# Routing steps placed in the wait for the cosine, token ids summed in one column set, and the first expert's first matrix loaded and split in the dense layer

### What does this kernel compute?

```python
# after attention: x is [2304, 512]
h = x @ w_in                      # [2304, 2048]
x = (h * np.cos(h)) @ w_out       # [2304, 512]
logits = x @ w_gate               # [2304, 8]
expert_idx = np.argmax(logits, axis=1)
probs = np.exp(logits - logits.max(-1, keepdims=True))
probs /= probs.sum(-1, keepdims=True) + 1e-09
for e in range(8):
    mask = expert_idx == e
    y = np.maximum(x[mask] @ w1[e], 0.0) @ w2[e]
    out[mask] = probs[mask, e][:, None] * y
```

### What does the change do?

The routing steps of a chunk are issued ahead of the product `chunk_times` rather than behind it, in eight parts at chunks 7, 8 and 10 to 15 rather than in six at 6, 8 and 10 to 13. The tile number that goes into the id columns is counted in units of 128 (BT is 384), so that the two matmul operands, position and tile number, are added into the same 144 columns of PSUM by six matmuls rather than into 288 columns by three. The first expert's pieces 0 to 3 (its first matrix) are loaded first; `RAW_SLOT` gives each piece the place in the raw buffer from which it can be loaded at that time. ScalarE splits these four after its last cosine; VectorE splits three of them before it waits for the last accumulation and the fourth between two copies. VectorE's other four stand two before and two behind the low part of the first tile's x. In each expert tile ScalarE takes the exponentials of the gate after the copy of the turned hidden columns.

```diff
-ROUTE_AT = (6, 8, 10, 11, 12, 13)
+ROUTE_AT = (7, 8, 10, 11, 12, 13, 14, 15)
+RANK_AT = 8
+PLACE_AT = 15
+RAW_SLOT = (0, 3, 5, 7, 1, 2, 4, 6)
...
-        ps_id = bank[7][:, 0:2 * COLS]
+        ps_id = bank[7][:, 0:COLS]
...
                 sp.wait_ge(xs_lo, KC * BLOCKS)
                 sp.wait_ge(h_done, FC * (BLOCKS - 1))
-                for n in (0, 3, 5, 7):
+                for n in range(KC):
                     load(n)
                 sp.wait_ge(h_done, FC * BLOCKS)
-                for n in (1, 2, 4, 6):
+                for n in range(KC, PIECES_E):
                     load(n)
...
-                    pool.iota(tile_no[:, :], pattern=[[1, TT]], base=1, channel_multiplier=0,
+                    pool.iota(tile_no[:, :], pattern=[[P, TT]], base=P, channel_multiplier=0,
...
             ff_block(BLOCKS - 1, 1, True)
 
+            def split_e(e, par, n):
+
+                act.wait_ge(rawe_in[n], 16 * (e + 1))
+                hi, _, src = piece_e(par, n)
+                act.activation(hi, src, ACT.Copy).then_inc(ehi_done, 1)
+
+            act.wait_ge(h_done, FC * BLOCKS)
+            for n in range(KC):
+                split_e(0, 0, n)
+
             act.wait_ge(acc_done, FC * BLOCKS)
             act.wait_ge(x2_stored, 16 * TT * (BLOCKS - 1))
             act.wait_ge(x2T_done, TT * (BLOCKS - 1))
...
             act.activation(last_T[1][:, :, :], ps_last_T[1][:, :].rearrange("p (c n) -> p c n", c=KC), ACT.Copy)\
                 .then_inc(last_T_act, 1)
 
-            def split_e(e, par, n):
-
-                act.wait_ge(rawe_in[n], 16 * (e + 1))
-                hi, _, src = piece_e(par, n)
-                act.activation(hi, src, ACT.Copy).then_inc(ehi_done, 1)
-
-            for n in range(PIECES_E):
+            for n in range(KC, PIECES_E):
                 split_e(0, 0, n)
 
             def xg_copy(g):
...
                 act.activation(xg_hi[:, :, :], ps_xT[:, :].rearrange("p (c n) -> p c n", c=KC), ACT.Copy)\
                     .then_inc(xg_hi_done, 1)
 
+            def share(g):
+
                 at_least(act, share_read, g)
                 act.activation(shares[:, :], x_g[:, DM:ROW], ACT.Exp).then_inc(share_done, 1)
 
             xg_copy(0)
+            share(0)
 
             def tile(g, pieces):
 
...
                 relu(1)
                 xg_copy(g + 1)
                 hT_high(1)
+                share(g + 1)
                 for n in pieces[1:]:
                     split_e(*n)
 
...
                 def per_tile(t):
                     return t.unsqueeze(2).broadcast_to([P, TT, E])
 
+                wide = [P, TT, COLS]
                 if part == 0:
                     dve.wait_ge(logits_done, TT * (j + 1))
                     dve.wait_ge(route_const, 1)
                     then(1, dve.tensor_reduce(top[:, :], ps_logits, AX_X, ALU.max))
                     then(2, dve.tensor_tensor(onehot[:, :, :], ps_logits, per_tile(top[:, :]), ALU.is_equal))
+                    then(3, dve.tensor_tensor(onehot[:, :, :], onehot[:, :, :],
+                                              iota_e[:, :].unsqueeze(1).broadcast_to([P, TT, E]), ALU.mult))
+                if part == 1:
+                    then(4, dve.tensor_reduce(first[:, :], onehot[:, :, :], AX_X, ALU.max))
 
                     dve.wait_ge(below_free, j + 1)
                     dve.tensor_tensor(below[:, :, :], ps_logits, per_tile(top[:, :]), ALU.subtract)\
                         .then_inc(below_done, 1)
-                if part == 1:
-                    then(3, dve.tensor_tensor(onehot[:, :, :], onehot[:, :, :],
-                                              iota_e[:, :].unsqueeze(1).broadcast_to([P, TT, E]), ALU.mult))
-                    then(4, dve.tensor_reduce(first[:, :], onehot[:, :, :], AX_X, ALU.max))
                     dve.tensor_tensor(onehot_b[:, :, :], onehot[:, :, :], per_tile(first[:, :]), ALU.is_equal)\
                         .then_inc(oh_ready, 1)
                 if part == 2:
...
                     then(9, dve.tensor_scalar(slot_a[:, :], slot_i[:, :], 7, None, ALU.logical_shift_right))
                     then(10, dve.tensor_scalar(slot_b[:, :], slot_i[:, :], P - 1, None, ALU.bitwise_and))
                 if part == 4:
-                    then(11, dve.tensor_tensor(is_a[:, :, :], iota_b[:, :].unsqueeze(1).broadcast_to([P, TT, COLS]),
-                                               slot_a[:, :].unsqueeze(2).broadcast_to([P, TT, COLS]), ALU.is_equal))
+                    then(11, dve.tensor_tensor(is_a[:, :, :], iota_b[:, :].unsqueeze(1).broadcast_to(wide),
+                                               slot_a[:, :].unsqueeze(2).broadcast_to(wide), ALU.is_equal))
+                if part == 5:
                     dve.tensor_tensor(is_b[:, :, :], iota_b[:, 0:P].unsqueeze(1).broadcast_to([P, TT, P]),
                                       slot_b[:, :].unsqueeze(2).broadcast_to([P, TT, P]), ALU.is_equal)\
                         .then_inc(cols_ready, 1)
-                if part == 5:
-                    wide = [P, TT, COLS]
+                if part == 6:
                     dve.tensor_tensor(cols[:, :, 0, :], is_a[:, :, :], iota_p[:, 0:1].unsqueeze(2).broadcast_to(wide),
                                       ALU.mult).then_inc(cols_ready, 1)
                     dve.tensor_tensor(cols[:, :, 1, :], is_a[:, :, :], tile_no[:, :].unsqueeze(2).broadcast_to(wide),
                                       ALU.mult).then_inc(cols_ready, 1)
+                if part == 7:
                     dve.wait_ge(cols_ready, 3 * (j + 1))
-                    then(12, dve.tensor_scalar(tile_no[:, :], tile_no[:, :], float(TT), None, ALU.add))
+                    then(12, dve.tensor_scalar(tile_no[:, :], tile_no[:, :], float(BT), None, ALU.add))
 
             def first_chunks():
                 dve.sem_inc(rank_out, 1)
...
                         split_x(j + 1, 1 - par, SPLIT_AT.index(f))
                     if isinstance(j, int) and j == 0 and f % 2 == 0 and f // 2 < PIECES_FF - PIECES_EARLY:
                         split_ff(PIECES_EARLY + f // 2)
+                    if f in ROUTE_AT and not (isinstance(j, int) and j == 0):
+                        route(j - 1, ROUTE_AT.index(f))
                     chunk_times(n, f % 2)
-                    if not (isinstance(j, int) and j == 0):
-                        if 3 <= f < 3 + TT:
-                            x2T_copy(TT * (j - 1) + f - 3)
-                        if f in ROUTE_AT:
-                            route(j - 1, ROUTE_AT.index(f))
+                    if 3 <= f < 3 + TT and not (isinstance(j, int) and j == 0):
+                        x2T_copy(TT * (j - 1) + f - 3)
             first_chunks()
             ff_block(0, 0, False)
             with dve.Fori(0, BLOCKS // 2 - 1) as jj:
...
                 done[0] += 1
                 dve.wait_ge(rt_end, done[0])
 
+            for n in range(KC - 1):
+                split_e(0, 0, n)
             dve.wait_ge(acc_done, FC * BLOCKS)
             dve.wait_ge(x2_stored, 16 * TT * (BLOCKS - 1))
             dve.tensor_copy(x2[1][:, :], ps_acc[1][:, :]).then_inc(acc_out_dve, 1)
...
                 dve.wait_ge(x2T_done, TT * (BLOCKS - 1) + t + 1)
                 dve.tensor_copy(last_T[t][:, :, :], ps_last_T[t][:, :].rearrange("p (c n) -> p c n", c=KC))\
                     .then_inc(last_T_dve, 1)
-            for part in range(6):
+                if t == 0:
+                    split_e(0, 0, KC - 1)
+            for part in range(len(ROUTE_AT)):
                 route(BLOCKS - 1, part)
 
             then(dve.scalar_tensor_tensor(out=count_i[:, :], in0=next_e[:, :], scalar=float(P - 1), in1=start_e[:, :],
...
             then(dve.tensor_scalar(count_s[:, :], count_i[:, :], 7, None, ALU.logical_shift_right))
 
             dve.wait_ge(ids_done, BLOCKS)
-            then(dve.tensor_copy(id_f[:, :, :], ps_id.rearrange("p (c n) -> p c n", c=2)))
-            then(dve.scalar_tensor_tensor(out=id_t[:, :], in0=id_f[:, 1, :], scalar=float(P), in1=id_f[:, 0, :],
-                                          op0=ALU.mult, op1=ALU.add))
-            dve.tensor_scalar(id_g[:, 0:COLS], id_t[:, :], -float(P), 0.0, ALU.add, ALU.max).then_inc(ids_ready, 1)
-
-            then(dve.tensor_scalar(gone[:, :], id_f[:, 1, :], 0.0, float(NOBODY + P), ALU.is_equal, ALU.mult))
-            then(dve.scalar_tensor_tensor(out=id_s[:, :], in0=id_t[:, :], scalar=-float(P), in1=gone[:, :],
+            dve.tensor_scalar(id_g[:, 0:COLS], ps_id, -float(P), 0.0, ALU.add, ALU.max).then_inc(ids_ready, 1)
+
+            then(dve.tensor_scalar(gone[:, :], ps_id, 0.0, float(NOBODY + P), ALU.is_equal, ALU.mult))
+            then(dve.scalar_tensor_tensor(out=id_s[:, :], in0=ps_id, scalar=-float(P), in1=gone[:, :],
                                           op0=ALU.add, op1=ALU.add))
             then(dve.tensor_scalar(tiles_f[:, :], count_s[:, :], 1.0, None, ALU.max))
             then(dve.tensor_copy(n_tiles[:, :], tiles_f[:, :]))
...
```

(29 more changed lines are left out.)

### What did one profiled run look like?

One profiled execution on the slowest core, in us unless ns is written; L12 is line 12 of the kernel. 1 busy time (PEld: TensorE's weight loads), 2 busy tenths in 40 slices (PEclk: granted clock), 3 DMA queues, 4 the chain that ended last, 5 costly groups with the idle time before them and its releaser, 6 DMA issues.

```text
span 912.9 us, 16970 instructions
## 1 busy us (share of the span) xinstructions
PE 832.2 (91%) x5839; PEld 704.9 (77%) x5840; DVE 567.6 (62%) x984; ACT 397.1 (43%) x708; POOL 337.2 (37%) x446
## 2 busy tenths in 40 slices
PE   6779878999998998999999899846999999999996
PEld 4667657898987987897898798635888888888784
DVE  3998887876567567656656755756562645626621
ACT  4777765544333432433433333244452543525521
POOL 6888884433333333333333333311122222122221
PEclk9987999999999999999999999976999999999998
DMA  9999950100000000000000002126543615436101
GB/s 202 210 200 207 187 123 25 70 24 35 1 2 1 35 2 1 34 1 0 34 0 1 0 36 94 71 69 229 198 143 121 219 63 195 148 112 219 41 32 43
DMA packets 91426, 78.21 MB, mean 86 GB/s; under 512 B 66414, under 2 KB 71022, under 8 KB 91376
## 3 DMA queue, kind: packets, MB, share of 16 engines
q1 hardware_dynamic: 83184, 57.74, 23.7%
q0 software_dynamic: 3680, 11.11, 3.6%
q10 hardware_dynamic: 4512, 8.68, 3.0%
HBM read 68.01 MB, written 10.56 MB: 86 GB/s over the span
## 4 chain that ended last, share of the span: by engine, by line
PE 62%; DVE 24%; issue 6%; ACT 5%; DMA 1%; DVEq 0%; POOL 0%; SPq 0%; POOLq 0%
PE psum L1376 17%; PE psum L1521 10%; PE psum L1504 9%; PE psum L1361 6%; PE psum L1363 6%; PE psum L1362 5%; DVE w L1124 4%; DVE turns L1019 2%; PE psum L1513 2%; ACT angle L814 2%; DVE angle L1024 2%; DVE angle L1021 1%; ACT angle L812 1%; DVE sum_l L961 1%; PE psum L1394 1%
## 5 line engine op out<-in xcount | busy, mean ns | idle before, releaser
L1376 PE MATMUL psum<-w_out,g_hi 128*128 128x512 f32 x576 | 183.3, 399 | 2.9 <-POOL g_lo L628 2.9
L812 ACT ACTIVATE angle<-angle 128x384 f32<-128x384 f32 x96 | 50.5, 526 | 261.2 <-DVE angle L1024 261.2
L626 POOL TENSOR_SCALAR g_hi<-turns 128x384 fp32r<-128x384 f32 x96 | 51.4, 535 | 288.5 <-DVE turns L1029 284.9
L1361 PE MATMUL psum<-x_hi,w_in 128*128 128x384 f32 x384 | 135.3, 352 | 16.6 <-DVE turns L1029 14.9
L1363 PE MATMUL psum<-x_hi,w_in 128*128 128x384 f32 x384 | 130.0, 339 | 0.0
L1362 PE MATMUL psum<-x_lo,w_in 128*128 (+1 forms) x384 | 128.6, 335 | 0.0
L1376 PEld LDWEIGHTS psum<-w_out,g_hi 128*128 128x128 f32 x576 | 107.1, 189 | 22.5 <-POOL g_lo L628 4.1
L1029 DVE TENSOR_TENSOR turns<-angle,psum 128x384 f32<-128x384 f32 x96 | 53.2, 555 | 107.6 <-ACT angle L814 107.1
L1504 PE MATMUL psum<-w,xg_hi 128*128 128x512 f32 x352 | 113.2, 403 | 6.8 <-DVE xg_lo L1180 6.8
L1521 PE MATMUL psum<-w,hT_hi 128*128 128x512 f32 x352 | 113.1, 403 | 2.2 <-DVE hT_lo L1201 2.2
L1376 PE MATMUL psum<-w_out,g_lo 128*128 128x512 f32 x288 | 114.4, 397 | 0.0
(11 more groups left out here) (169 smaller groups left out, 1379.9 us busy)
## 6 DMA issues: line engine op xcount, KB each, us to landing
raw_e<-in_moe_w_dram SPq DMA_DIRECT2D x64, 512.0 KB, 5.9
q_nat<-in_q_dram SPq DMA_DIRECT2D x32, 144.0 KB, 4.3
v_grp<-in_v_dram SPq DMA_DIRECT2D x16, 288.0 KB
x_rows<-x SPq DMA_DIRECT2D x18, 256.0 KB, 2.2
v_win<-in_v_dram SPq DMA_DIRECT2D x64, 70.0 KB
k_nat<-in_k_dram SPq DMA_DIRECT2D x30, 144.0 KB, 4.4
raw<-in_moe_w_in_dram ACTq DMA_DIRECT2D x8, 512.0 KB, 6.1
raw<-in_moe_w_out_dram ACTq DMA_DIRECT2D x8, 512.0 KB, 3.4
```

The source lines that it names most:

```text
L626: pool.tensor_scalar(g_hi[r][:, :], turns[r][:, :], 1.0, 1.0, ALU.mult, ALU.mult).then_inc(ghi_done, 1)
L812: act.activation(angle[r][:, :], angle[r][:, :], ACT.Abs).then_inc(act_step, 1)
L1361: pe.matmul(ps_h[r][:, 0:BT], w_in[:, 0, k, cut], hi, start=k == 0, stop=False)
L1376: ins = pe.matmul(ps_acc[t][:, :], g[r][:, cut], w_out[:, f, a, :], start=f == 0 and g is g_hi and a == 0, stop=f == FC - 1 and g is g_lo)
```

### What were the times without the change?

| what | value |
|---|---|
| median of 3 runs | 915.82 us (911.76 to 917.16) |
| the profiled execution: time, span | 914.54 us, 912.9 us |
| busy share: TensorE, VectorE, ScalarE, GpSimd | 91%, 62%, 43%, 37% |
| TensorE busy in 250 to 330 us (dense layer), granted clock | 76.92 of 80 us, 1.00 |
| from one chunk's accumulation to the next on TensorE | 4.20 us (522.47 to 526.67 us) |
| TensorE busy in 590 to 625 us (end of the dense layer, routing), granted clock | 13.54 of 35 us, 0.68 |
| TensorE busy in 625 to 912 us (experts), granted clock | 276.84 of 287 us, 0.98 |

### What was predicted before the run?

It took TensorE as the dense layer's limit, busy 77 of 80 us, waiting mostly for VectorE's product. Gains of 12 + 3 + 5.5 + 0.8 - 0.8 = 20.5 us gave 895.3 us; it predicted 895.5, range 888 to 905.

### Faster or slower?

Faster: a run takes 2.7% less time than it did.

The changed kernel takes 891.2 us (median of 4 runs, 887.73 to 895.57) against 916.49 us before; the ratio is 0.9729, with a 95% interval of 0.966 to 0.9798. That is 25.3 us, 2.7%, against 20.3 us forecast.

The account below looks back on a forecast made before the run.

Parts of the forecast that it names:

- The steps now stand in that hole: Dense layer: routing steps fill VectorE's 1.24 us idle for the cosine before each product; seven of eight parts fit.
- waits for their own results: Dense layer, way to a slower kernel: steps waiting so delay products a microsecond on 40 chunks, 930 us; slower: 0.03.
- a collision of the steps in the hole with GpSimd: Dense layer, other form of the slower way: products delayed a microsecond on 40 chunks, 930 us; slower: 0.03.
- The pair of column products: Dense layer: the one part exceeding VectorE's cosine wait, by about 0.1 us, absorbed by TensorE's 4.2 us chunk.
- 12 of the 13.5 us: Dense layer: of TensorE's 13.5 us in 18 waits for VectorE's product, 12 us are removed.
- 3 us in the tail: Dense layer's tail: 3 us removed, as the last chunks' chain also starts earlier; its cold matmuls may stay cold.
- 5.5 us go: Behind the dense layer: splits no longer delay the first expert's low half of x; gather and ScalarE's copy set the start.
- 0.8 us more: Path to the gather: adding ids in one column removes a 0.46 us copy and the following sum, saving 0.8 us.
- 0.8 us back: Cost: early splits may hold VectorE's last accumulator copy, and six narrow matmuls replace three wide ones: 0.8 us lost.
- The experts' part stays as it was: Expert tiles behind the hand-over: no change in time claimed.

### Why was the prediction right, and where its terms were wrong?

The forecast was 895.5 us, in a range of 888 to 905; 891.2 us was measured, 25.3 us below the kernel before.

**The main cause.** The kernel got faster because TensorE no longer waits in the routed blocks of the dense layer for the product of h and its cosine: that gave 19.2 us of the 23.8 by which the stretches behind the first accumulation with w_out shrank. Two edits do this together: VectorE's routing steps stand in front of the product, and their timing fits TensorE's, with the rank matmuls at chunk 8 rather than 9 and the first part, which reads the logits, at chunk 7 rather than 6. With these two alone, on top of the kernel before, it took 892.1 us (ratio 0.9767), and the stretch from the first accumulation to the last w_in matmul shrank from 432.9 to 413.5 us, as in the full change (413.7 us).

**"The steps now stand in that hole" of 1.24 us of VectorE's wait for the cosine.** Right for the changed kernel, but the reason given, that each step is short enough, was not enough. A step in front of the product also puts whatever it waits for in front of the product. With the steps moved and nothing else the dense stretch shrank by 2.0 us only (time 912.3 us): in a routed block VectorE stood 2.87 us at chunk 6 for logits that TensorE computes after the accumulation of chunk 5, and 2.91 us at chunk 10 for ranks that it computes after that of chunk 9. With the ranks and first part retimed and the steps left behind the product it shrank by 11.4 us (905.5 us), with both by 19.4. The two retimings were not tried one by one. The prediction named waits for their own results as the way to a slower kernel, and did not see that the retiming was what held them off.

It also feared a collision of the steps in the hole with GpSimd. The traces show the reverse: it is behind the product, where GpSimd works on it, that steps got longer. The pair of column products, priced at 1.36 us from the kernel before, took 1.1 us in the hole, and the step on the tile number that follows took 0.17 us rather than 0.87, which ended with GpSimd's low half (510.63 to 511.88 us). VectorE's row of that step behind the product in the kernel before, then in the kernel with the two edits alone:

```profile
511.04 0.87 DVE L1086 TENSOR_SCALAR tile_no<-tile_no 128x3 f32<-128x3 f32 x1
```

```profile
487.59 0.17 DVE L1086 TENSOR_SCALAR tile_no<-tile_no 128x3 f32<-128x3 f32 x1
```

How much of the 19.2 us is this stands open, since in chunks without a step the same GpSimd work lengthens VectorE's last angle step instead (1.36 us rather than 0.56).

**"12 of the 13.5 us" of waits.** The mechanism held and the size was too small: 19.2 us between the first accumulation and the last w_in matmul. All waits in the routed blocks went, and each had cost more than its idle time. In the kernel before, one block's accumulations with w_out begin at 501.53, 506.55 and 511.9 us and at 517.7 us, 5.0, 5.4 and 5.8 us apart where 4.2 is undisturbed, so 0.8, 1.2 and 1.6 us are lost, at waits that the trace shows as 0.55, 0.83 and 1.22 us. TensorE's rows of the kernel before there (the idle time in brackets):

```profile
501.53 0.63 PE L1376 MATMUL psum<-w_out,g_hi 128*128 128x512 f32 x2
...
504.34 0.44 PE L1361 MATMUL psum<-x_hi,w_in 128*128 128x384 f32 x1 [0.55 <-DVE turns L1029]
...
506.55 0.69 PE L1376 MATMUL psum<-w_out,g_hi 128*128 128x512 f32 x2
...
509.70 0.45 PE L1361 MATMUL psum<-x_hi,w_in 128*128 128x384 f32 x1 [0.83 <-DVE turns L1029]
...
515.50 0.44 PE L1361 MATMUL psum<-x_hi,w_in 128*128 128x384 f32 x1 [1.22 <-DVE turns L1029]
...
517.72 0.63 PE L1376 MATMUL psum<-w_out,g_hi 128*128 128x512 f32 x2
```

That is some 0.3 us more for each wait; 18 waits of it are about 5 us by estimate, and with the 13.5 us they make 18.5 of the 19.2.

**"3 us in the tail"**, from the last w_in matmul to the end of the last accumulation. It was 0.7 us. The term itself was right: with the routing steps moved and retimed and nothing else, the tail fell from 11.8 to 8.7 us. The change's early splits of the first expert's weights took 2.4 us back, which the prediction did not price. They start on VectorE while GpSimd still has to write the last product's low half, which then took 1.84 us rather than 0.99; TensorE waited 2.6 us for it, and its last nine accumulation matmuls ran at a granted clock of 0.56, in 3.9 us. With the splits held until that low half was written, the wait was 1.7 us, the clock stayed at 1.00, the matmuls took 2.4 us and the tail 8.7 us rather than 11.1. The Trainium skill, "SBUF — State Buffer", section "Who interferes with whom", says that VectorE and GpSimd share one pair of SBUF ports under an exclusive lock, that a VectorE instruction with two SBUF inputs contends for it with a GpSimd instruction that reads SBUF, and that the order of issue decides who blocks. The trace agrees: the first split reads two SBUF tiles and ran from 577.29 to 578.77 us, the low half started inside it at 577.79 us and got longer. The splits paid too, 4.55 us for three against 3.50 with the low half out of the way.

**"5.5 us go" at the hand-over, "0.8 us more" from the ids, "0.8 us back".** From the end of the last accumulation to the first tile it was 6.2 us (25.9 to 19.7), against 5.5 in sum. The first term held: TensorE's wait for the first tile's low half fell from 6.8 to 1.4 us. The 0.8 us back did not come: VectorE began its copy of the last accumulator 0.03 us after the accumulation's end, and from the last column product to the first read of the ids it takes 1.06 us in both kernels. The id column did what was said: from VectorE's first read of the ids to the issue of the gather it was 2.68 us and is 1.76.

**"The experts' part stays as it was".** The first tile (from its first matmul to the second tile's) did not: 18.3 us against 15.1. TensorE reaches the second tile's rows earlier than their gather lands, and waits 2.17 us; its clock fell behind that wait to 0.57 (the wait, then the stretch behind it with its granted clock):

```profile
613.45 0.71 PE L1506 MATMUL psum<-ident,x_g 128*128 128x128 f32 x4 [2.17 <-DMA x_g<-x_rows,idx_g]
```

```profile
613.40:617.40 4.00, 3.95 (x15) 3.28 (x16) 1.13 (x2) 1.66 (x4) 0.00 (x0) 0.57 0.73 274
```

The gather took 6.58 us from issue to landing with the DMA engines full of the second expert's weights (395 GB/s), where most take 3.5 us. It took 6.6 us in the kernel before as well, where nobody waited for it yet. With those loads held back the gather took 3.4 us and the first tile 14.5 us, though TensorE then waited 4.2 us in the second tile because the loads came late.

The early splits are thus paid back almost in full: with all eight put back the kernel took 894.1 us, and the tail, hand-over and first tile together 48.5 us against 49.1. That the sum came out near was partly luck: 7.2 us too little in the dense layer, 0.7 at the hand-over and 0.9 in the later tiles stood against 5.5 us too much, 2.3 in the tail and 3.2 in the first tile. By stretches the change is worth 23.8 us. The medians differ by 25.3 us, and where the other 1.5 us come from is not shown: the stage ahead of the dense layer, which the change leaves alone, moved by 9 us over nine profiled executions, and was longer after the change in the two that are compared here.

### What carries over to other kernels?

Before a step is moved into a gap of another engine's wait, look at what the step itself waits for: its producer must be timed to it, and the move alone may be worth little (here 2 us of 19 in the dense layer). Work filled into the idle time of one engine should start behind the last instruction on the critical path with which it shares a port, here by one wait, and an earlier start of a stage has to be checked against the transfers that stage needs next. TensorE's short waits cost more than the idle time that the profile prints: take the distance between the same instruction of two iterations instead.

### What did the runs show of the hardware?

A wait of TensorE of 0.5 to 1.2 us cost 0.3 to 0.4 us on top of its printed idle time. After waits of 1.3, 1.7 and 2.45 us in the tail the granted clock stayed at 1.00, after 2.6 and 2.85 us (the changed kernel and the one before) it was 0.56 over the next 3.9 us; in the first tile, where TensorE had worked since 603.3 us, at 0.50 until 607 and at 0.98 over the next 3 us, a wait of 2.17 us was followed by 0.57 over 4 us. GpSimd's low half took 1.84 us beside VectorE's splits and 0.99 without them; three splits took 4.55 us beside it and 3.50 without. A gather of 128 rows took 6.6 us beside weight loads at 395 GB/s and 3.4 us with those loads held back.
